# Weight splits shared with GpSimd, and a reordered start, in a fused attention and MLP kernel

## The diff under test

The LO part of tiles 0 to 6 is made by two engines: slots 0 and 1 by VectorE, slot 2 by GpSimd, with a semaphore `w_third` that the gate projection waits for as well. The x of units 3 and 6 is turned one gap later. The split that gives way does so for two gaps instead of one, and then stands behind the split of h. In the first six steps ScalarE rounds a weight tile behind the activation, not ahead of it. The gates of units 0 and 1 are one Sigmoid pass instead of Tanh and a linear pass, with a table load between them and the first square. On VectorE unit 0's second scan stands ahead of the product with k.

```diff
-        places = {... 3: (21, 24, 27), ... 6: (52, 54, 56), ...}
+        places = {... 3: (21, 24, 28), ... 6: (52, 54, 57), ...}
 def gives_way(n):
-    return any(at == 5 for u, at in windows(3 * n + 3))
+    return any(at == 5 for gap in (3 * n + 3, 3 * n + 4) for u, at in windows(gap))
 # TensorE, ahead of the gate projection
                 elif NATIVE <= n < NATIVE + LATE:
                     pe.wait_ge(w_ready, w_order(j))
+                    pe.wait_ge(w_third, w_order(j))
 # ScalarE, gate_rev (gate_fwd likewise)
+                if u < LEAD:
+                    nc.scalar.activation(f, f, ACT.Sigmoid).then_inc(rev_gated, 1)
+                    return
                 nc.scalar.activation(f, f, ACT.Tanh, scale=0.5).then_inc(rev_tanh, 1)
-                act.wait_ge(rev_tanh, u + 1)
+                act.wait_ge(rev_tanh, u - LEAD + 1)
                 nc.scalar.activation(f, f, ACT.Copy, scale=0.5, bias=0.5).then_inc(rev_gated, 1)
 # ScalarE, start and loop
-            nc.scalar.preload_act_table_set("silu_and_others")
+            nc.scalar.preload_act_table_set("sigmoid_and_others")
             gate_rev(0)
             ...
             gate_fwd(1)
+            nc.scalar.preload_act_table_set("silu_and_others")
             squares(0)
             ...
-                if split_in(n) is not None:
+                if n >= NATIVE and split_in(n) is not None:
                     split_w1(split_in(n))
             ...
                                      ACT.Silu).then_inc(act_made, 1)
+                if n < NATIVE and split_in(n) is not None:
+                    split_w1(split_in(n))
                 attention(3 * n)
 # VectorE, split_w1
-                nc.vector.tensor_tensor(w1_slots(j, LO), w1_slots(j, LO, wraw), w1_slots(j, HI).bitcast(F32),
-                                        ALU.subtract).then_inc(w_ready, 1)
+                nc.vector.tensor_tensor(w1_slots(j, LO)[:, 0:2, :], w1_slots(j, LO, wraw)[:, 0:2, :],
+                                        w1_slots(j, HI)[:, 0:2, :].bitcast(F32), ALU.subtract).then_inc(w_ready, 1)
 # VectorE, start
             inverse(0)
+            decay_over_end(0)
             gate_k(0)
-            decay_over_end(0)
             gate_q(0)
 # VectorE, loop over n
                 attention(3 * n)
-                if n > 0 and split_in(n - 1) is not None and gives_way(n - 1):
-                    split_w1(split_in(n - 1))
             ...
                     split_h(n, tokens.size)
+                if n > 0 and split_in(n - 1) is not None and gives_way(n - 1):
+                    split_w1(split_in(n - 1))
                 attention(3 * n + 2)
                 if split_in(n) is not None and not gives_way(n):
                     split_w1(split_in(n))
 # GpSimd
+            def split_third(j):
+                pool.wait_ge(w_hi, w_order(j))
+                if j < LONE:
+                    pool.wait_ge(tile_down, LONE + j + 1)
+                nc.gpsimd.tensor_tensor(w1_slots(j, LO)[:, 2, :], w1_slots(j, LO, wraw)[:, 2, :],
+                                        w1_slots(j, HI)[:, 2, :].bitcast(F32), ALU.subtract).then_inc(w_third, 1)
             ...
                 for r in range(3):
                     attention(3 * n + r)
+                if split_in(n) is not None:
+                    split_third(split_in(n))
```

More of the change, by code:

```diff
@@ L172, in fused @@
         x_first = sem("x_first")
-        w_hi, w_ready, w_late = sem("w_hi"), sem("w_ready"), sem("w_late")
+        w_hi, w_ready, w_third, w_late = sem("w_hi"), sem("w_ready"), sem("w_third"), sem("w_late")
         gate_up, val_up, tile_down = sem("gate_up"), sem("val_up"), sem("tile_down")
@@ L230, in by_bank @@
             return x.rearrange("p (r m) -> p r m", r=2)
-        places = {2: (10, 15, 19), 3: (21, 24, 27), 4: (31, 34, 38), 5: (42, 45, 49), 6: (52, 54, 56), 7: (58, 60, 63)}
+        places = {2: (10, 15, 19), 3: (21, 24, 28), 4: (31, 34, 38), 5: (42, 45, 49), 6: (52, 54, 57), 7: (58, 60, 63)}
         for u in range(2 * B, UNITS):
@@ L633, in gate_fwd @@
                 act.wait_ge(fwd_loaded[u % IN], 16 * (u // IN + 1))
+                if u < LEAD:
+                    nc.scalar.activation(f, f, ACT.Sigmoid).then_inc(fwd_gated, 1)
+                    return
                 nc.scalar.activation(f, f, ACT.Tanh, scale=0.5).then_inc(fwd_tanh, 1)
-                act.wait_ge(fwd_tanh, u + 1)
+                act.wait_ge(fwd_tanh, u - LEAD + 1)
                 nc.scalar.activation(f, f, ACT.Copy, scale=0.5, bias=0.5).then_inc(fwd_gated, 1)
```

## The computation

```python
f = 1.0 / (1.0 + np.exp(-f_logit))                 # B, H, S, D = 4, 8, 768, 48
for t in range(S):                                 # gated linear attention
    state = f[:, :, t, :, None] * state + np.einsum('bhd,bhe->bhde', k[:, :, t], v[:, :, t])
    y[:, :, t] = np.einsum('bhd,bhde->bhe', q[:, :, t], state)
x = y.transpose(0, 2, 1, 3).reshape(3072, 384)
xn = x / np.sqrt(np.mean(x * x, -1, keepdims=True) + 1e-06) * rms_g
x = (silu(xn @ w_gate) * (xn @ w_val)) @ w_out     # d_ff 1536
return np.maximum(x @ w_in, 0.0) ** 2 @ moe2_w_out # d_ff 2048
```

## Baseline

| | |
|---|---|
| time, median of 3 runs | 935.62 us (935.08 to 936.38) |
| profiled execution, own time | 934.78 us |
| its span in the profile | 930.6 us |
| TensorE busy | 922.8 us (99%) |
| VectorE busy | 504.8 us (54%); 9.9 of 10 us in 30 to 40 us, 9.8 in 40 to 50 |
| ScalarE busy | 347.2 us (37%) |
| GpSimd busy | 143.5 us (15%) |
| VectorE scan of a unit, L776 and L791 | 1.2 us each, 24 of each |
| ScalarE pass over one of unit 0's gate halves, L627 | 0.63 us |
| granted clock of TensorE | 1.00 |

### One profiled run, no edit

How to read it: one execution, slowest core, us unless ns; L and a number is a source line. 1 busy time by engine, 2 the same in 40 slices (tenths; PEclk the granted TensorE clock), 3 DMA queues, 4 the chain that set the end, 5 groups by cost and what they waited for, 6 DMA issues and landing times.

```text
span 930.6 us, 16705 instructions
## 1 busy us (share of the span) xinstructions
PE 922.8 (99%) x6994; PEld 767.4 (82%) x6994; DVE 504.8 (54%) x991; ACT 347.2 (37%) x623; POOL 143.5 (15%) x152
## 2 busy tenths in 40 slices
PE   8999999999999999999999999999999999999998
PEld 7998788888888888888888888888888888888887
DVE  7887777868785777677222254334343343343332
ACT  5765343324333333332233343342332332332332
POOL 1147111111220211111014431001010010010000
PEclk9999999999999999999999999999999999999999
DMA  9932321112230311200033320000100100200001
GB/s 334 342 110 73 105 93 60 59 60 93 72 105 16 137 60 60 92 1 2 1 119 102 94 92 1 35 35 1 68 1 1 69 1 0 68 1 1 35 0 37
DMA packets 27809, 61.29 MB, mean 66 GB/s; under 512 B 2641, under 2 KB 11601, under 8 KB 27729
## 3 DMA queue, kind: packets, MB, share of 16 engines
q1 hardware_dynamic: 27296, 59.88, 19.1%
q10 hardware_dynamic: 432, 0.30, 0.1%
HBM read 50.72 MB, written 9.44 MB: 65 GB/s over the span
## 4 chain that ended last, share of the span: by engine, by line
PE 95%; DVE 2%; issue 2%; DMA 1%; SPq 0%; POOL 0%; ACT 0%; POOLq 0%; DVEq 0%
PE bank L485 31%; PE bank L610 21%; PE bank L524 20%; PE bank L505 16%; PE bank L429 1%; PE bank L400 1%; PE bank L454 1%; PE bank L434 1%; PE bank L461 1%; DMA vn<-in_vt 1%; PE bank L537 0%; DVE wts L881 0%; DVE hp_raw L951 0%; DVE xs L864 0%; DVE fqk L776 0%
## 5 line engine op out<-in xcount | busy, mean ns | idle before, releaser
L485 PE MATMUL bank<-xp,wts 128*128 128x512 f32 (+1 forms) x1368 | 310.4, 378 | 0.1
L485 PEld LDWEIGHTS bank<-xp,wts 128*128 128x128 f32 x1368 | 241.7, 188 | 45.7 <-issue 0.3
L610 PE MATMUL bank<-xp,wts 128*128 128x512 f32 x864 | 211.4, 389 | 0.0
L524 PE MATMUL bank<-hp,wts 128*128 128x512 f32 x846 | 207.0, 389 | 0.0
L610 PEld LDWEIGHTS bank<-xp,wts 128*128 128x128 f32 x864 | 162.2, 188 | 33.7
L524 PEld LDWEIGHTS bank<-hp,wts 128*128 128x128 f32 x846 | 158.8, 188 | 33.0
L681 ACT CAST hp<-hp_raw 128x512 fp32r<-128x512 f32 (+1 forms) x172 | 104.3, 606 | 208.4 <-DVE hp_raw L951 120.2
L972 DVE TENSOR_TENSOR hp_raw<-act_out 128x512 f32<-128x512 f32 x96 | 80.8, 842 | 178.7 <-ACT act_out L757 178.7
L887 DVE TENSOR_TENSOR hp<-hp_raw,hp 128x512 fp32r<-128x512 f32 (+1 forms) x172 | 119.2, 693 | 93.3 <-ACT hp L681 93.1
L505 PE MATMUL bank<-hp,wts 128*128 128x512 f32 (+1 forms) x684 | 159.9, 378 | 0.0
L505 PEld LDWEIGHTS bank<-hp,wts 128*128 128x128 f32 x684 | 120.8, 188 | 22.8
(11 more groups left out here) (68 smaller groups left out, 563.6 us busy)
## 6 DMA issues: line engine op xcount, KB each, us to landing
fqk<-in_qkf SPq DMA_DIRECT2D x24, 512.0 KB, 4.9
vn<-in_vt SPq DMA_DIRECT2D x24, 288.0 KB, 5.2
wts_raw<-in_w SPq DMA_DIRECT2D x12, 576.0 KB, 11.3
fqk<-in_qkf SPq DMA_DIRECT2D x24, 260.0 KB, 4.1
fqk<-in_qkf SPq DMA_DIRECT2D x24, 256.0 KB, 3.3
wts_raw<-in_w SPq DMA_DIRECT2D x16, 384.0 KB, 3.5
x2d<-x2s SPq DMA_DIRECT2D x6, 768.0 KB, 4.7
xp_raw<-x2d SPq DMA_DIRECT2D x6, 768.0 KB, 4.4
```

The source lines that it names most:

```text
L485: mm = nc.tensor.matmul(banks[bank][:, 0:tokens.size], wts[:, slot, wpart, bass.ts(t, P)], xp[c % 2][:, xpart, t, tokens], start=(i == 0), ...
L524: mm = nc.tensor.matmul(banks[ACC2[t]][:], wts[:, 2 * j + 1, wpart, bass.ts(t, P)], hp[(N1 + m) % HS][:, hpart, :], start=(j == 0 and i == 0),
L610: mm = nc.tensor.matmul(banks[UP2[m % 4]][:], wts[:, 2 * j, wpart, bass.ts(t, P)], xp[g % 2][:, xpart, t, :], start=(i == 0), stop=(i == 3 ...
```

## Timing with the edit

Change in run time: +0.38%.

The changed kernel takes 939.18 us (median) against 935.62 before: ratio 1.0038, 95% interval 1.0027 to 1.0048. It is slower by 3.6 us, and outside the forecast range (934.3 to 938.4). One of its seven runs took 2429.18 us, in a slow state; without it the median is 938.97 us.

What follows compares the result with a forecast made beforehand. TensorE, busy 922.8 of 930.6 us, was taken as the bound, with any new wait paid in full. Start 0.2, step 7 0.95, step 10 0.4, GpSimd 0.1, unit 6 -0.5: +1.15 us, 936.7 us, range 934.3 to 938.4.

Steps and rivals of the forecast that it cites:

- step 7's projection: Gate projection at 37.71 us: tile 4's split falls behind three operations, 1.39 less GpSimd's 0.45, so +0.95 us.
- the 0.62 us of waiting for ScalarE ahead of step 5: Up projection of step 5: its 0.62 us wait goes as activation precedes weight rounding; step 7's +0.95 swallows the gain.
- two of the three waits for the turned x: At L461: turning x of units 3 and 6 one gap later removes waits of 0.3 and 0.6 us.
- the one of unit 6: Unit 6's x, turned one gap later: nets -0.5 us.
- the term for GpSimd's third: Weight splits: GpSimd takes 0.45 us off step 7's delay, has time for it, but slows VectorE beside it, about +0.1.
- the term for step 10: Before step 10: tile 0's split goes behind the same three operations, partly offset by the earlier value projection, +0.4 us.
- The start: Unit 0's k transpose and warm-up matmuls move about 0.6 us later, partly hidden by a 0.31 us DMA wait: +0.2 us.
- the first transpose of k: Start, unit 0: k's product one scan (1.22 us) later, one ScalarE pass (0.63) fewer ahead; transpose about 0.6 us later.
- The other side: VectorE, freed of 0.45 us at seven splits, ends both moved splits in time; three waits go, 934.0 us; no separate chance.

## Looking back

### Why the prediction was right in its cause and wrong in its size

**The main cause.** The loss comes from VectorE's new order of the weight splits. With that order alone put back, the changed kernel takes 935.66 us instead of 939.18, the same as before (935.41); with that order alone put into the kernel before, it takes 938.07 us. That is 2.65 us of the 3.6; about one more came only with the rest of the change beside it, and it is as large as what the fall of TensorE's clock costs (below). The gate projections of steps 7 and 10 need a split of a weight tile that now stands behind a hidden product, a split of x and a split of h (at step 10 the split of x was ahead of it before too), and TensorE waits 1.83 and 1.84 us for it, when it waited for no weights at all before.

**The direction, the place and the two waits** were forecast: step 7's projection would be delayed because the split moves behind 1.39 us of other work, and step 10's for the same reason. The forecast also said that the 0.62 us of waiting for ScalarE ahead of step 5 would go and be swallowed at step 7, that two of the three waits for the turned x would go, and that the one of unit 6 would net 0.5 us. All three waits are gone in the trace after, and unit 6's gave 0.43 us. Measured from the first up projection, step 7 comes 1.34 us later in the kernel with the order alone (39.83 - 18.11 against 37.71 - 17.33), close to the 1.39.

**Three sizes were off.** The total was forecast as +1.15 us (936.77 us by its own sum, written as 936.7) and came to +3.6. The steps that failed are the term for GpSimd's third, the term for step 10, and a term for the clock that was not there.

1. *GpSimd's third of each weight split was to give 0.45 us back at step 7, and to slow VectorE by 0.1 in all.* It gave nothing and cost some 0.25 us there: counted from the first up projection, step 7 is 1.50 us later than before in the changed kernel, not 0.95, and 1.25 us later with only the third back on VectorE. The trace shows why. VectorE's operations that read two tiles in SBUF stand still while GpSimd's subtraction runs. The split of unit 0's x takes 1.30 us at 31.43 instead of 0.51, while GpSimd's first third runs from 31.33 to 32.33; the tiny minimum in front of step 6 takes 0.94 instead of 0.17; tile 0's split, the first of the two that the row at 53.08 joins, takes 1.75 us where the others take 0.95, and GpSimd's thirds end at 54.01. The split of x at 38.35, which reads one of its two operands from a TensorE bank, takes 0.54 us beside GpSimd, as it does without. GpSimd, timeline of the changed kernel:

```profile
31.33 1.00 POOL L1024 TENSOR_TENSOR wts<-wts_raw,wts 128x384 fp32r<-128x384 f32 x1 [6.15 <-ACT wts L675]
...
37.07 1.95 POOL L1024 TENSOR_TENSOR wts<-wts_raw,wts 128x384 fp32r<-128x384 f32 x2
...
51.86 2.15 POOL L1024 TENSOR_TENSOR wts<-wts_raw,wts 128x384 fp32r<-128x384 f32 x2
```

and VectorE beside it, same kernel:

```profile
31.43 1.30 DVE L885 TENSOR_TENSOR xp<-xp_raw,xp 128x384 fp32r<-128x384 f32 x1
...
53.08 2.62 DVE L892 TENSOR_TENSOR wts<-wts_raw,wts 128x768 fp32r<-128x768 f32 x2
```

  The two long operations end about their own undisturbed time after GpSimd's end (32.33 + 0.4, 54.01 + 0.8), as if they had begun only then. The Trainium skill, "SBUF — State Buffer", section "Who interferes with whom", says that a VectorE instruction with two SBUF inputs contends with a GpSimd one that reads SBUF, and that the ports they share are an exclusive lock; the trace agrees. With the third taken away and the old order in both, the kernel gains 0.5 us (935.66 to 935.18, with intervals that overlap). With the new order in both and the clock at 1.00 in both, it gains about 0.75: 938.06 us with TensorE kept busy, against 937.31 in the runs without the third whose clock did not fall. So the third is a small loss by itself, not the main one.

2. *Step 10 was to lose 0.4 us.* It lost 1.22 after step 7, and 1.09 in the kernel with the order alone. The forecast let the earlier value projection offset part of the moved work, and left out VectorE's own waits in that queue. In the kernel with the order alone the split stands behind a hidden product (0.41 us), a wait of 0.49 us for ScalarE's rounding of h and the split of h (0.43). In the changed kernel VectorE waits 0.34 us for ScalarE's part of x, splits x, splits h and only then splits the weights, the last for 1.68 us beside GpSimd:

```profile
51.61 0.49 ACT xp L671
52.10 0.02 issue
52.12 0.34 DVE xp L880
...
52.60 0.56 DVE hp L898
53.15 1.68 DVE wts L892
54.84 0.09 issue
54.93 3.00 PE bank L485 x18
```

3. *No term stood for the clock.* In the profiled execution the granted clock fell behind step 10's wait, which cost 1.41 us up to the next down projection. With TensorE kept busy by fourteen small matmuls in the two waits, the projections start about as late as ever, the clock stays at 1.00 and the time is 938.06 us, about 1 less, and the same as with the order alone (938.07), where the clock did not fall either. The Trainium skill, "TensorE: Matmul & The Clock Gate", section "What's actually happening", says that a gate lets through half or all of the pulses by how busy the array has been; the levels in the trace (0.50 and 1.00) agree.

**The start** was forecast at +0.2 us. In the profiled pair it is 1.03 us, but with the start alone put back the time is 938.71 us (ratio 1.0033 against 1.0038), and the DMA that the first products wait for landed at 11.86 us there. How much of this term is the change's is not settled; the medians differ by 0.47 us, within their intervals. The step behind it, that the first transpose of k moves 0.6 us later, shows in no trace: it began at 7.61, 8.34 and 8.84 us in three kernels with the old start and at 8.21 to 8.37 us in five with the new one.

**The other side**, that VectorE, freed of a third of every split, would run ahead of the moved splits (934.0 us), did not come about. In front of step 7 VectorE was busy 9.87 of the 10 us from 30 to 40 us, as before (9.86): it saved 0.41 us on tile 3's split (0.94 for 1.35) and lost 0.79 and 0.77 us in the split of x and the minimum that GpSimd held up. In front of step 10 the moved split stands behind VectorE's waits for ScalarE, which do not shorten when VectorE's own work does.

In medians the loss of 3.5 us that goes with the order is then about 1 us of clock and 2.5 us of later projections. Without the new order the rest of the change comes to nothing that can be measured (935.66 us against 935.41, interval 0.9993 to 1.0011): the three waits that it removes (1.5 us in all) are met by smaller waits at the same two steps (0.59 and 0.78 us).

### What to carry to other kernels

When an engine that feeds a nearly always busy TensorE reorders its work, compare for each moved piece the time at which its consumer arrives with the time at which the new queue in front of it ends; count the engine's own waits in that queue too, not only the operations passed. Here step 7 lost the sum of the three operations (1.34 us for 1.39), while at step 10 a wait of 0.49 us for ScalarE came on top. A piece given to GpSimd may be no saving for VectorE where both read two SBUF tiles at the same moment: count the slowed neighbours too. And a wait of near 2 us on TensorE may cost more than its length, since the clock can fall behind it.

### What the runs showed of the hardware

- The clock's dip comes and goes. Behind two waits of 1.8 us it was there in five of six runs (mean granted clock 0.996 or 0.998), behind waits of 1.90 and 1.30 us in six of eleven, with 1.5 us between the medians; behind waits of 1.82 and 1.71 us in two of six; behind waits of 1.65 and 1.69 us in none of eleven, and behind waits under 0.8 us at these two steps in none of twenty-two. The lengths are those of one profiled execution each. It may follow the first wait or the second.
- A 128x8 minimum on VectorE (0.17 us alone) took 0.94 to 0.95 us beside a 128x384 subtraction on GpSimd, in all four kernels that have that subtraction there. Small operations are held up like large ones.
- The products that wait for an early DMA of 288 KB, issued in the same order, started anywhere from 10.55 to 11.86 us in the eight profiled executions, and the first up projection moved by nearly as much, from 17.33 to 18.55 us.
